# Score banks in two whole groups, one maximum and one exponential a tile, and loads in ScalarE's queue, in a fused attention and mixer kernel

**Profiler page.** How to read it: one execution, slowest core, us unless ns; L and a number is a source line. 1 busy time by engine, 2 the same in 40 slices (tenths; PEclk the granted TensorE clock), 3 DMA queues, 4 the chain that set the end, 5 groups by cost and what they waited for, 6 DMA issues and landing times. The chain is left out here.

```text
span 938.7 us, 15391 instructions
## 1 busy us (share of the span) xinstructions
PE 875.1 (93%) x5408; PEld 715.8 (76%) x5408; DVE 486.9 (52%) x831; ACT 385.6 (41%) x911; POOL 344.0 (37%) x209
## 2 busy tenths in 40 slices
PE   4969989999989799898998999999999999999998
PEld 3646767767767577676764789998989998989997
DVE  5948868789878888778852521321221321321111
ACT  4746756666657666666641441111111111111110
POOL 5578466866568665786204651000000000000000
PEclk9989999999999999999999999999999999999999
DMA  6687877899786988889556600000000000000101
GB/s 251 167 206 216 232 220 198 210 243 244 214 223 180 243 230 222 207 202 240 141 134 198 222 1 1 35 1 1 35 1 1 34 0 0 34 0 5 30 1 34
DMA packets 129666, 118.60 MB, mean 126 GB/s; under 512 B 10336, under 2 KB 112736, under 8 KB 129632
## 3 DMA queue, kind: packets, MB, share of 16 engines
q1 hardware_dynamic: 129632, 118.14, 46.5%
HBM read 56.75 MB, written 4.72 MB: 65 GB/s over the span
## 5 line engine op out<-in xcount | busy, mean ns | idle before, releaser
L831 DVE SCALAR_TENSOR_TENSOR hT<-trio,hT 128x384 fp32r<-128x384 f32 x96 | 53.5, 557 | 274.4 <-ACT hT L775 274.4
L354 PE MATMUL solo<-pT,v_keysA 128*64 128x256 f32 x576 | 164.2, 397 | 28.7 <-DMA pT<-stage 27.4
L688 PE MATMUL trio<-w_hi,hT 128*128 128x512 f32 x576 | 179.1, 392 | 0.0
L775 ACT ACTIVATE hT<-trio 128x384 fp32r<-128x384 f32 x96 | 47.3, 492 | 306.2 <-PE trio L677 306.2
L502 DVE TENSOR_REDUCE part_max<-trio 128x1 f32<-128x768 f32 x144 | 136.2, 946 | 69.8 <-PE trio L323 68.8
L354 PE MATMUL solo<-pT,v_keysB 128*64 128x256 f32 x576 | 164.2, 397 | 0.0
L516 DVE STREAM_TRANSPOSE stage<-probs 128x768 f32<-128x768 f32 x144 | 139.9, 971 | 17.4 <-DMA pT<-stage 15.5
L677 PE MATMUL trio<-uT_hi,w_hi 128*128 128x384 f32 x384 | 131.0, 341 | 0.0
L677 PE MATMUL trio<-uT_lo,w_hi 128*128 128x384 f32 x384 | 129.4, 337 | 0.0
L677 PE MATMUL trio<-uT_hi,w_lo 128*128 128x384 f32 x384 | 128.8, 335 | 0.0
L449 ACT ACTIVATE probs<-trio,neg_max 128x768 f32<-128x768 f32 x144 | 128.8, 894 | 0.0
(11 more groups left out here) (83 smaller groups left out, 1476.5 us busy)
## 6 DMA issues: line engine op xcount, KB each, us to landing
pT<-stage SPq DMA_DIRECT2D x256, 120.0 KB, 3.8
pT<-stage SPq DMA_DIRECT2D x256, 96.0 KB, 2.2
q_rawA<-in_q_dram SPq DMA_DIRECT2D x16, 576.0 KB, 7.8
k_rawA<-in_k_dram SPq DMA_DIRECT2D x16, 576.0 KB, 6.8
q_rawB<-in_q_dram SPq DMA_DIRECT2D x16, 576.0 KB, 11.5
k_rawB<-in_k_dram SPq DMA_DIRECT2D x16, 576.0 KB, 9.2
w_raw<-in_moe_w_ch_dram SPq DMA_DIRECT2D x16, 512.0 KB, 9.6
v_keysA<-in_v_dram SPq DMA_DIRECT2D x16, 288.0 KB, 3.0
```

Source lines behind the costliest of these rows:

```text
L354: mm = pe.matmul(ps_out[x * D:(x + 1) * D, 0:2 * P].rearrange("p (a n) -> p a n", a=4), v_keys[x][p][:, kt, :], pT[w][:, kt, :, s:s + 2, : ...
L688: mm = pe.matmul(ps_acc[:, n, :], hT[:, a, f % 2, n * P:(n + 1) * P], w2[b][:, f, :], start=(f == 0 and e == 0), stop=(f == NF - 1 and e = ...
L775: nc.scalar.activation(hT[:, 0, f % 2, :], ps_h[:, f % 2, 0:C3], ACT.Relu).then_inc(h_hi, 1)
L831: nc.vector.scalar_tensor_tensor(out=hT[:, 1, f % 2, :], in0=ps_h[:, f % 2, 0:C3], scalar=0.0, in1=hT[:, 0, f % 2, :].bitcast(F32), op0=AL ...
```

**Starting point.**

| what | value |
|---|---|
| profiled execution, its own time | 940.48 us |
| span of its instructions | 938.7 us |
| TensorE busy, share of the span | 875.1 us, 93% |
| VectorE, ScalarE, GpSimd busy | 486.9, 385.6, 344.0 us |
| mean granted TensorE clock | 0.988 of full |
| normalisations (L533), one a pair: first and last start | 69.8 and 503.6 us |
| DMA share, 300 to 400 us | 0.87 |

**Task.**

```python
q_pool = q.reshape(B, H, S // 2, 2, D).mean(axis=3)      # B, H, S, D = 4, 8, 1152, 64
scores = np.matmul(q_pool, k.transpose(0, 1, 3, 2)) / np.sqrt(D)
attn = np.exp(scores - scores.max(axis=-1, keepdims=True))
attn = attn / (attn.sum(axis=-1, keepdims=True) + 1e-09)
x = np.matmul(attn, v)                     # then (B, 576, 512), heads side by side
u = x + ((x.transpose(0, 2, 1) @ U) @ V).transpose(0, 2, 1)
out = u + np.maximum(u @ w_ch1, 0.0) @ w_ch2             # 512 -> 2048 -> 512
```

**Modification.** The six banks become two groups of three. A tile's scores fill one group, one maximum and one exponential read it whole. `probs` has two buffers, not three. Turned probabilities get a half bank beside the turned last query tile, and the turned output goes into the bank of the values products. All values products of a pair run in steps 0 to 7 of the next. `pT` and `stage` are laid out so that a move's run in a partition is one piece. Loads of k and v, and of q from the third pair on, are issued by ScalarE.

```diff
-            probs = [sb(f"probs{n}", [P, S]) for n in range(3)]
-            pT = [sb(f"pT{w}", [P, NKT, 4, SLOTS[w], BLOCK]) for w in range(2)]
-            stage = [sb(f"stage{w}", [P, LATE_KTS, 4, SLOTS[w], BLOCK]) for w in range(2)]
+            probs = [sb(f"probs{n}", [P, S]) for n in range(2)]
+            pT = [sb(f"pT{w}", [P, 4, NKT, SLOTS[w], BLOCK]) for w in range(2)]
+            stage = [sb(f"stage{w}", [P, 4, LATE_KTS, SLOTS[w], BLOCK]) for w in range(2)]
...
-            ps_late = [trio[n][:, 0:2, 0:C3] for n in range(2)]
-            ps_early, ps_probs = trio[0][:, 2:3, 0:C3], trio[1][:, 2:3, 0:C3]
-            ps_turn, ps_out = solo[1], solo[0]
+            ps_scores = [trio[n][:, :, 0:C3] for n in range(2)]
+            ps_out, ps_probs, ps_halves = solo[0], solo[1][:, 0:C3], solo[1][:, C3:BANK]
...
-            PIECES = [(0, 1), (1, 3), (3, 6), (6, 9)]
-            W0_AT = {7: 0, 8: 1}
-            W0_AFTER = {0: 2, 1: 3}
-            W1_AT = {2: 0, 3: 1, 4: 2, 5: 3}
-            COPY_AT = {2: 0, 6: 1}
-            TURN_AT = 6
+            VALUES_AT = {0: (0, 6, 9), 1: (0, 0, 2), 2: (0, 2, 4), 3: (0, 4, 6),
+                         4: (1, 6, 9), 5: (1, 0, 2), 6: (1, 2, 4), 7: (1, 4, 6)}
+            COPY_AT = {3: 0, 7: 1}
+            Q_LOADS_AT, TURN_AT = 3, 8
...
-                            sp.dma_start(pT[w][c * BLOCK:(c + 1) * BLOCK, 0:LATE_KTS, a, :, :]
-                                         .rearrange("p k s n -> p k (s n)"),
-                                         stage[w][a * BLOCK:(a + 1) * BLOCK, :, c, :, :]
-                                         .rearrange("p k s n -> p k (s n)")).then_inc(moved[w][p], 16)
+                            sp.dma_start(pT[w][c * BLOCK:(c + 1) * BLOCK, a, 0:LATE_KTS, :, :]
+                                         .rearrange("p k s n -> p (k s n)"),
+                                         stage[w][a * BLOCK:(a + 1) * BLOCK, c, :, :, :]
+                                         .rearrange("p k s n -> p (k s n)")).then_inc(moved[w][p], 16)
...
-                    if c == 0 and not (begin and t < 2):
-                        pe.wait_ge(probs_late, n - 1)
-                    if c == LATE and not (begin and t == 0):
-                        pe.wait_ge(probs_early, n)
+                    if not (begin and t < 2):
+                        pe.wait_ge(probs_done, n - 1)
...
-                            for c in range(3):
-                                scores(*ahead, c, begin=first and t < MID)
-                        for c in range(LATE, 3):
-                            turn_probs(i, t, c, first)
-                        if t in W0_AFTER and not first:
-                            values(m - 1 + p, 1 - p, 0, W0_AFTER[t])
...
+                            scores(*ahead, begin=first and t < MID)
+                        if t in VALUES_AT and not first:
+                            values(m - 1 + p, 1 - p, *VALUES_AT[t])
                         if t == TURN_AT and not first:
                             turn_out(i - 1)
-                        if t == TURN_AT + 1 and not first:
+                        turn_probs(i, p, t, first)
+                        if t == TURN_AT and not first:
                             turn_halves(i - 1)
...
-                        act.wait_ge(probs_turned, (3 - LATE) * (n - 2))
-                        act.wait_ge(staged, n - 2)
+                        act.wait_ge(probs_turned, n - 1)
+                        act.wait_ge(staged, n - 1)
...
+                    nc.scalar.activation(probs[(p + t) % 2][:, :].rearrange("p (c n) -> p c n", c=3), score_banks(p, t),
+                                         ACT.Exp, bias=neg_max[:, t:t + 1], accum_out=row_sum[:, p, t:t + 1]
+                                         ).then_inc(probs_done, 1)
...
                     for t in range(NQT):
                         softmax(i, p, t, first)
                         if t in COPY_AT and not first:
                             copy_out(i - 1, COPY_AT[t])
-                        for c in range(LATE, 3):
-                            copy_probs(i, t, c, first)
+                        copy_probs(i, t, first)
+                        if t == Q_LOADS_AT and more:
+                            for x in range(2):
+                                act.wait_ge(q_added[x], i + 2)
+                                load_q(x, i + 2)
+                    if not last:
+                        if not first:
+                            act.wait_ge(out_full, 2 * i)
+                        for x in range(2):
+                            load_v(x, i + 1, 1 - p)
+                    if more:
+                        for x in range(2):
+                            act.wait_ge(k_cut[x], i + 2)
+                            load_k(x, i + 2)
...
-                    nc.vector.tensor_reduce(part_max[:, t, 0:1], late_bank(p, t), XY, ALU.max).then_inc(max_part, 1)
...
+                    nc.vector.tensor_reduce(neg_max[:, t:t + 1], score_banks(p, t), XY, ALU.max, negate=True
+                                            ).then_inc(max_ready, 1)
...
-                        if t == TURN_AT + 1 and not first:
-                            normalise(i - 1)
-                        if t == (TURN_AT + 2) % NQT and not first:
-                            normalise_halves(i - 1)
                         if t < MID:
                             row_max(i, p, t + 1)
                         elif not last:
                             row_max(i + 1, 1 - p, 0)
+                        if t == TURN_AT and not first:
+                            normalise(i - 1)
                         turn_blocks(m, p, t, first)
+                        if t == TURN_AT and not first:
+                            normalise_halves(i - 1)
```

More of the change, by code:

```diff
@@ L119, in pooled_attention_mixer @@
             scores_full = sem("scores_full")
-            max_part, max_ready = sem("max_part"), sem("max_ready")
-            probs_early, probs_late = sem("probs_early"), sem("probs_late")
+            max_ready = sem("max_ready")
+            probs_done = sem("probs_done")
             probs_turned = sem("probs_turned")
-            pT_done = [sem(f"pT_done{c}") for c in range(3)]
+            pT_done = sem("pT_done")
             staged, early_used = sem("staged"), sem("early_used")
@@ L144, in tiles, with score_banks @@
                 return NQT * i + t
[L146 to L152, removed]
+            def score_banks(p, t):
+                return ps_scores[(p + t) % 2]
             def half_of(t):
@@ L223, in pair @@
                     move(i, p, 0)
[L224 to L234, removed]
                 each_pair(sp, pair)
-                sp.wait_ge(out_full, 2 * PAIRS - 2)
                 move(PAIRS - 1, 1, 1)
@@ L292, in pair @@
                     else:
-                        pool.wait_ge(scores_full, 3 * tiles(i, 0))
+                        pool.wait_ge(scores_full, tiles(i, 0))
+                        pool.wait_ge(k_cut[1], i + 1)
                     for x in range(2):
+                        cut_queries(x, i + 1, 1 - p)
+                    for x in range(2):
+                        if x == 1:
+                            pool.wait_ge(k_cut[0], i + 2)
                         cut_keys(x, i + 1, 1 - p)
-                        pool.wait_ge(k_cut[x], i + 2)
-                        cut_queries(x, i + 1, 1 - p)
                 each_pair(pool, pair)
@@ L310, in _, with scores @@
             def _(pe):
-                def scores(i, p, t, c, begin=False):
+                def scores(i, p, t, begin=False):
                     n = tiles(i, t)
-                    if c == 0 and t < 2:
+                    if t < 2:
                         pe.wait_ge(k_cut[t], i + 1)
                         pe.wait_ge(q_cut[t], i + 1)
-                    if c == 0 and not (begin and t < 2):
-                        pe.wait_ge(probs_late, n - 1)
-                    if c == LATE and not (begin and t == 0):
-                        pe.wait_ge(probs_early, n)
+                    if not (begin and t < 2):
+                        pe.wait_ge(probs_done, n - 1)
@@ L321, in scores @@
                     parts = [(x, at, h) for x, at in query_cols(t) for h in range(2)]
-                    for e, (x, at, h) in enumerate(parts):
-                        mm = pe.matmul(chunk_bank(p, t, c), qT[x][p][h][:, at:at + P], kT[x][p][:, c * C3:(c + 1) * C3],
-                                       start=(e == 0), stop=(e == len(parts) - 1))
+                    for c in range(3):
+                        for e, (x, at, h) in enumerate(parts):
+                            mm = pe.matmul(score_banks(p, t)[:, c, :], qT[x][p][h][:, at:at + P],
+                                           kT[x][p][:, c * C3:(c + 1) * C3],
+                                           start=(e == 0), stop=(e == len(parts) - 1))
@@ L325, in scores, with turn_probs @@
                     mm.then_inc(scores_full, 1)
-                def turn_probs(i, t, c, first):
```

(148 more changed lines are left out.)

34 lines of the change are left out of this document (7 added, 27 removed).

**Estimate beforehand.** The prediction took TensorE as the engine nearest its limit in the attention, though also standing still for moved blocks and score banks. Its sum, 940.7 - 23 - 12 + 10 + 1, gave about 916 us, range 893 to 936.

**Outcome.** Change in run time: +3.8%.

The kernel got slower: 974.3 us (median of 4 runs, 968.9 to 983.2) against 939.6 us; the ratio is 1.038, 95% interval 1.028 to 1.048. The profiled execution of the changed kernel took 979.65 us and its span is 977.8 us; 938.7 us was the span before. The last normalisation starts at 543.8 us instead of 503.6 us: the 40 us lie in the attention part, and the mixer behind it takes as long as before (434.0 against 435.1 us from there to the end). The twelve pairs in the loop, by the times of their normalisations, come every 32.9 us instead of every 29.6.

The account below looks back on a forecast made before the run.

Parts of the forecast that it names:

- Nearly all of the 23 us of waiting for moved blocks comes back: In the attention, TensorE's waits for moved transposed blocks that values products read, roughly 23 us, would nearly all vanish.
- Long runs speed the moves: In the attention's block moves, one run per partition instead of short runs, counted within the roughly 23 us expected back.
- A second group of three banks gives back most of 12 us: In the attention, score banks get a partner, so most of TensorE's roughly 12 us wait for ScalarE's reading comes back.
- 1 lost: After the attention loop a whole pair of values products is left, costing about 1 to 2 us, summed as 1.
- Issues by ScalarE give back 10 us: At pair ends, six ScalarE load issues, plus one-step VectorE normalisation, would cost 0.6 us a pair, 10 us total.
- It ends slower if ScalarE's issues and two probability buffers lock the engines into a chain, 955 us: At each pair's end, four chained engines lose over 3 us against 2.2 won: about 955 us; chance of slower 0.08.
- The mixer does not change: The matrix part behind the attention, over 400 us, was expected to keep its time.

**Why the prediction was wrong.**

916 us was predicted, with 893 to 936 as the range, and faster with a chance of 0.86; 974.3 us were measured, 1.038 times the time before.

**The main cause is that the loads, moved from SyncE's queue into ScalarE's, ran beside the block moves that the next pair waits for.** Before, one queue held all transfers. The loads stood in it behind the moves of both halves and left while VectorE was still filling the staging buffer for the next second half (a pair's tiles 4 to 8): from 305.48 us on, 5.3 us ahead of the end of its filling (310.75); a move landed in 2.3 us (median). After, v and k left at the pair's end, 0.9 us ahead of that point (303.78 against 304.72), and q at tile 3, 10.9 us behind it, while the moves still ran; a move landed in 6.6 us. With the loads put back behind the moves and all else changed, the kernel took 900.5 us: this placement alone costs 74 us (ratios to the kernel before: 1.038 and 0.958). With 8 of 128 partitions loaded, at the same moments and from the same queue, it took 904.2 us, so the cost is in the transfers and not in their issue. With the loads still issued by ScalarE, but q two tiles later and k one tile earlier, it took 914.8 us, so most of it hangs on the moment and not on the queue. The reverse holds too: the loads' part alone (with GpSimd's new order), put into the kernel before, took it from 942.2 to 1006.4 us.

**How a slow move becomes a longer pair.** The second half of a pair, its tiles 4 to 8, has one staging buffer. VectorE fills it from tile 4 to tile 8, the moves empty it, and tile 4 of the next pair waits for that. In one pair of the changed kernel, the one with the longest of these waits, the emptying took 21.3 us (304.72 to 326.05), and the next fill lasted until 340.69: 36.0 us for the round, where the mean pair of the loop took 32.9. In a pair of the kernel before, where the last loads also still ran beside the first moves, the emptying took 16.9 us (310.75 to 327.68); with the loads put back behind the moves it took 13.6 us and the round 26.1 (316.59 to 342.68). VectorE's turns at these ends, in the kernel before, in the changed one, and with the loads put back:

```profile
309.77 0.98 DVE L516 STREAM_TRANSPOSE stage<-probs 128x768 f32<-128x768 f32 x1
...
327.68 0.98 DVE L516 STREAM_TRANSPOSE stage<-probs 128x768 f32<-128x768 f32 x1 [1.93 <-DMA pT<-stage]
```

```profile
339.72 0.97 DVE L503 STREAM_TRANSPOSE stage<-probs 128x768 f32<-128x768 f32 x1
```

```profile
341.71 0.97 DVE L504 STREAM_TRANSPOSE stage<-probs 128x768 f32<-128x768 f32 x1
```

The busy table of the changed kernel (us of the stretch, busy time and instructions of TensorE, its weight loads, VectorE, ScalarE, GpSimd; granted clock; DMA share; GB/s) shows both halves of that round:

```profile
304.00:326.00 22.00, 14.64 (x109) 10.23 (x107) 11.85 (x14) 10.38 (x19) 15.24 (x9) 0.96 0.97 235
326.00:340.00 14.00, 13.70 (x96) 11.14 (x97) 9.74 (x10) 5.96 (x12) 4.48 (x4) 0.81 0.44 95
```

For 22 us the DMA engines are full (0.97) and TensorE works 14.64 us of 22; for the next 14 us TensorE works nearly all the time and the DMA engines less than half. The same table with the loads put back behind the moves:

```profile
316.00:330.00 14.00, 14.00 (x107) 9.99 (x106) 11.80 (x14) 8.92 (x17) 13.45 (x10) 1.00 1.01 284
330.00:342.60 12.60, 12.30 (x103) 9.96 (x103) 10.34 (x11) 7.55 (x15) 6.68 (x4) 1.00 0.75 212
```

There the loads left 5.2 us ahead of the end of the filling (311.35 against 316.59 us), so that about half of their time lay where no move was due; the first moves still had the rest of them in the queue ahead, until near 321 us. TensorE is busy in both stretches.

In the changed kernel, from 303 to 327 us, the loads' queue had 47.3% of the engines' time and the moves' 46.4%, but not side by side in equal parts. From 304 to 308 us six moves were issued, and only the loads' queue moved anything, though a move lands in 2.1 us at the quickest. From 320 to 324 us, with the loads of q just arrived and moves waiting, the loads had 75.4% and the moves 26.7% (queue: packets, MB, share of 16 engines; first 304 to 308 us, then 320 to 324; q10 is ScalarE's queue, q1 SyncE's):

```profile
q10 hardware_dynamic: 347, 0.86, 70.9%
```

```profile
q10 hardware_dynamic: 156, 0.67, 75.4%
q1 hardware_dynamic: 108, 0.25, 26.7%
```

So a queue of their own gave the moves no way past the loads: in both stretches the loads took most of the engines while moves waited. The Trainium skill, page "DMA: Bandwidth & Descriptors", section "Queues, rings and completion order", says that each DMA engine takes the queues that have work in turn, packet by packet. No run here shows these turns one by one, and equal parts of the time did not come of them: 156 packets against 108 from 320 to 324 us, 75.4% against 26.7%.

**Step by step.**

- "Nearly all of the 23 us of waiting for moved blocks comes back": the step that failed. The prediction held that short runs and one shared queue made the moves slow, and took the loads' leaving the queue as a gain; it read the 23.12 us for 32 moves as a fault of the queue, and did not see that the order in it made all loads leave ahead of the moves, during the filling. That row is time of issuing, some 0.6 us a move; with the loads put back behind the moves, where TensorE's wait for blocks is down to 12.5 us, 32 issues still take 20.55 us. In the whole run TensorE's wait for moved blocks, which the prediction scaled to 23 us from 18.8 (the pairs' times give 22), rose from 27.4 to 50.7 us, and VectorE's for staging, 15.5 us before and in no term of the sum, to 78.5. The DMA share of 0.87 was in the table before; no term asked what else would run when a move must land.
- "Long runs speed the moves": not shown. Alone in the kernel before, long runs gave 0.990 of the time, with an interval from 0.978 to 1.001, at 592 ns an issue against 610.
- "A second group of three banks gives back most of 12 us": the wait for a score bank did go, from 14.1 us in the whole run before to no row at all. But TensorE's wait for the exponential whose probabilities it turns rose from 0.7 to 30.8 us, so in the change as measured this term wasn't won. With the loads put back behind the moves that wait is 10.7 us, and the rest of the change is worth 4.2% (ratio 0.958, 0.952 to 0.963), some 40 us, where the prediction without its 10 us for ScalarE's issues gives 34 (23 and 12 won, 1 lost); in the loop a pair takes 26.9 us instead of 29.6. How that divides among banks, values pieces and runs wasn't separated.
- "Issues by ScalarE give back 10 us": not measured apart, and rather too little. TensorE's wait for the exponential is 30.8 us in the changed kernel, 29.9 with thinned loads and 36.6 with the loads at other moments, all issued by ScalarE, and 10.7 us with SyncE issuing them: 19 us and more. The times differ by less (904.2 and 914.8 against 900.5 us), but those two kernels also wait less for moved blocks, TensorE not at all and 1.2 us against 12.5.
- "It ends slower if ScalarE's issues and two probability buffers lock the engines into a chain, 955 us": the direction came true by another way. With all issues kept and the transfers thinned the kernel took 904.2 us.
- "The mixer does not change": right, 434.0 us against 435.1 from the last normalisation to the end.

TensorE's granted clock fell where TensorE stood. It was 0.81 of full from 326 to 340 us, a mean between its two levels (2.4 and 1.2 GHz): TensorE had stood 6.2 us for moved blocks until 326.00, and from 326 to 330 us, though busy throughout, it was granted 0.50, the lower level; from 332 us on 1.00. Over the span it was 0.966, and 0.996 with the loads put back behind the moves. The share of the 74 us that belongs to the clock wasn't measured apart.

**What to carry to other kernels.**

Where the DMA engines are near full, as here at 0.87, a transfer's place in a queue also fixes when it leaves and what it runs beside; ask of every transfer that is moved to another queue which urgent one it will now run beside. Find the buffer whose round (fill, move, fill again) sets the period, and put bulk loads into the part of the round in which nothing urgent moves. A part of a change can hide the gain of the rest: here 40 us won and 74 lost stood in one diff, and putting that one part back showed both.

**What the runs showed of the hardware that was not expected.**

Runs six times as long hardly made the block moves between partitions faster. Alone in the kernel before, they took the median landing of the two halves' moves from 3.8 and 2.2 us to 3.4 and 2.1. In the kernel with the loads put back behind the moves, once the loads are through, the DMA view from 316 to 330 us holds about 240 GB/s at a full DMA share; in the kernel before, with runs of 512 and 640 bytes, it is also about 240 from 319 to 324 us. While the loads ran, the same views show 443 and 437 GB/s as the highest slices. The Trainium skill, page "DMA: Bandwidth & Descriptors", section "Why small descriptors are slow (HBM only)", says that transfers within SBUF don't suffer from small descriptors; these runs agree for 512 bytes and more, within the noise of 0.990 (0.978 to 1.001) of the kernel's time. The DMA view with the loads put back behind the moves, 316 to 330 us, in 40 slices:

```profile
DMA  8999999999999999999899999999999999996958
GB/s 356 395 421 421 421 421 395 356 290 323 323 329 413 443 261 204 242 252 241 220 263 231 263 252 231 263 242 241 252 220 252 252 241 242 220 222 167 241 141 193
```

From the fifteenth slice on hardly anything but moves is left, and the rate falls while the engines stay full. So a move's bytes cost more engine time here than a load's.
